# Values in one piece at the end of a period, sums behind the next maxima, and other periods for one broadcast and three loads

**Profiler page.** One profiled execution on the slowest core, in us unless ns is written; L12 is line 12 of the kernel. 1 busy time (PEld: TensorE's weight loads), 2 busy tenths in 40 slices (PEclk: granted clock), 3 DMA queues, 4 the chain that ended last, 5 costly groups with the idle time before them and its releaser, 6 DMA issues.

```text
span 904.2 us, 15455 instructions
## 1 busy us (share of the span) xinstructions
PE 890.0 (98%) x5646; PEld 835.0 (92%) x5646; DVE 507.2 (56%) x1017; ACT 500.6 (55%) x997; POOL 202.4 (22%) x199
## 2 busy tenths in 40 slices
PE   8989899999999999999999999999999999999998
PEld 6878899999999999999999989999899998999997
DVE  4776874544545536332213688576576576576565
ACT  3566654554545445422232788566576567566665
POOL 9662452434333434211543000000000000000000
PEclk9999899999999999999999999999999999999999
DMA  5775323233233232103310600200200200200001
GB/s 134 191 199 137 100 61 80 73 85 75 54 87 74 67 93 55 54 22 98 122 62 15 235 1 1 70 1 1 70 0 0 70 0 0 70 0 0 36 1 36
DMA packets 52005, 57.09 MB, mean 63 GB/s; under 512 B 25201, under 2 KB 35930, under 8 KB 51946
## 3 DMA queue, kind: packets, MB, share of 16 engines
q1 hardware_dynamic: 51658, 56.10, 22.4%
q10 hardware_dynamic: 288, 0.20, 0.1%
HBM read 37.16 MB, written 9.49 MB: 52 GB/s over the span
## 4 chain that ended last, share of the span: by engine, by line
PE 94%; DVE 3%; ACT 1%; DMA 1%; SPq 1%; issue 1%; DVEq 0%; ACTq 0%
PE M_ps L730 8%; PE M_ps L731 8%; PE M_ps L732 8%; PE S_ps L829 5%; PE S_ps L828 5%; PE S_ps L827 5%; PE O_ps L801 4%; PE O_ps L799 4%; PE O_ps L800 4%; PE M_ps L801 4%; PE M_ps L799 4%; PE M_ps L800 4%; PE S_ps L629 3%; PE T_ps L678 2%; PE T_ps L828 2%; PE T_ps L829 2%
## 5 line engine op out<-in xcount | busy, mean ns | idle before, releaser
L730 PE MATMUL M_ps<-x,w_h 128*128 128x288 f32 x576 | 171.7, 298 | 0.0
L731 PE MATMUL M_ps<-x,w_l 128*128 128x288 f32 x576 | 170.2, 295 | 0.0
L732 PE MATMUL M_ps<-x,w_h 128*128 128x288 f32 x576 | 170.1, 295 | 0.0
L730 PEld LDWEIGHTS M_ps<-x,w_h 128*128 128x128 f32 x576 | 108.8, 189 | 1.6
L731 PEld LDWEIGHTS M_ps<-x,w_l 128*128 128x128 f32 x576 | 108.8, 189 | 0.1
L732 PEld LDWEIGHTS M_ps<-x,w_h 128*128 128x128 f32 x576 | 108.6, 189 | 0.0
L1211 ACT ACTIVATE away<-rest 128x384 f32<-128x384 f32 x96 | 50.5, 526 | 98.9 <-DVE rest L1006 98.9
L863 DVE TENSOR_REDUCE neg_max<-S_ps 128x1 fp32r<-128x192 f32 (+4 forms) x160 | 71.1, 482 | 58.2 <-PE S_ps L629 57.9
L1317 POOL TENSOR_TENSOR h_l<-h_f,h_h 128x288 fp32r<-128x288 f32 x48 | 39.3, 819 | 226.0 <-ACT h_h L1144 226.0
L1116 ACT ACTIVATE pt_h<-T_ps 128x448 fp32r<-128x448 f32 (+1 forms) x88 | 44.2, 502 | 78.8 <-PE T_ps L679 77.9
L928 DVE TENSOR_TENSOR m_tmp<-M_ps,m_tmp 128x288 f32<-128x288 f32 x48 | 21.9, 457 | 116.0 <-PE M_ps L732 115.8
(11 more groups left out here) (138 smaller groups left out, 2278.6 us busy)
## 6 DMA issues: line engine op xcount, KB each, us to landing
qk_hl<-qk_hm SPq DMA_DIRECT2D x64, 144.0 KB, 2.5
qk_raw<-qT SPq DMA_DIRECT2D x32, 144.0 KB, 2.9
qk_raw<-kT SPq DMA_DIRECT2D x32, 144.0 KB, 3.4
w_raw<-w SPq DMA_DIRECT2D x12, 384.0 KB, 4.6
y_d<-y_out SPq DMA_DIRECT2D x32, 144.0 KB, 1.8
y_raw<-y_d SPq DMA_DIRECT2D x6, 768.0 KB, 4.9
out<-o_out SPq DMA_DIRECT2D x17, 256.0 KB, 2.1
win_raw<-w_in SPq DMA_DIRECT2D x16, 256.0 KB, 6.9
```

The costliest lines, as they stand in the source:

```text
L730: mm(o, w_h, x_h, start=k == 0, stop=False)
L731: mm(o, w_l, x_h, start=False, stop=False)
L732: last = mm(o, w_h, x_l, start=False, stop=k == KM - 1)
```

**Starting point.**

- time, median of 3: 901.82 us
- profiled execution: 906.03 us, span 904.2 us
- TensorE busy: 890.0 us, 98% of the span
- VectorE busy: 507.2 us, 56%
- ScalarE busy: 500.6 us, 55%
- GpSimd busy: 202.4 us, 22%
- chain that ended last: PE 94%, DVE 3%, ACT 1%, DMA 1%
- mean granted TensorE clock: 0.994

**Computes.**

```python
scores = where(block_i >= block_j, scale * q @ k.T, -1e9)
attn = exp(scores - max(scores)); attn /= sum(attn) + 1e-9
x = (attn @ v), heads side by side          # 2304 tokens x 512
h = max(x @ w1, x @ w2, x @ w3)             # 768 wide
y = h @ w_out                               # 512
g = (y @ w_in) * cos(y @ w_in)              # 2048 wide
out = g @ w_out2                            # 2304 x 512
```

**Patch.** In bare periods TensorE issues all four pieces of the values after the maxima's turn `m`; VectorE does `sums` of the head before (lag 3 and no longer 2) behind the maxima `s1` and `s0`, and not at its list's end; its steps `x1` to `x4`, which do nothing for these heads, leave the list. The broadcast of the first pair's inverses that goes through DRAM is issued in period 12, right behind its store, and not first in period 13. Of the weights' loads of periods 11 and 12 the last of 11 goes to 12, and the last three of 12 go to 13.

```diff
--- before.py
+++ after.py
@@ -87,19 +87,20 @@
 
 LAG = {"x1": 1, "x2": 1, "x3": 1, "x4": 1, "vA": 2, "vB": 2, "vC": 2, "vD": 2, "take": 2, "sum": 2, "inv": 3, "inv_out": 3,
        "inv_in": 4, "norm0": 5, "norm1": 4, "norm_high": 4, "norm_low": 4, "split": -1, "load": -1, "load_v": 0, "split_v": 1,
-       "sums": 2, "inverse": 3, "spread": 3, "norm": 3, "high_soon": 3, "low_soon": 3}
+       "sums": 3, "inverse": 3, "spread": 3, "norm": 3, "high_soon": 3, "low_soon": 3, "inv_soon": 3}
 
 
 TURNED = H
 SOON = TURNED - 1
+NEXT = TURNED + 1
 SQUARE = 32
 LAG = {"full": LAG, "bare": LAG}
 PE_PERIOD = {
-    "bare": ["s1", "s0", "x1", "vA", "x2", "s4", "x3", "x4", "vB", "m", "vC", "vD"],
+    "bare": ["s1", "s0", "x1", "x2", "s4", "x3", "x4", "m", "vA", "vB", "vC", "vD"],
     "full": ["vA", "s1", "vB", "s0", "x1", "x2", "vC", "vD", "G1", "x3", "s4", "G3", "x4", "m", "G2"],
 }
 DVE_PERIOD = {
-    "bare": ["s1", "s0", "s4", "inverse", "spread", "norm", "norm_low", "W1", "low_soon", "x1", "x2", "x3", "x4", "W2", "sums"],
+    "bare": ["s1", "s0", "sums", "s4", "inverse", "spread", "norm", "norm_low", "W1", "W2", "low_soon"],
     "full": ["s0", "inv", "norm1", "norm0", "x1", "s1", "norm_low", "G1", "x2", "s4", "x3", "G3", "W1", "G2",
              "x4", "W2"],
     "end": ["inv", "G1", "norm1", "norm0", "norm_low", "G3", "G2"],
@@ -115,7 +116,7 @@
 }
 SP_PERIOD = {
     "bare": ["load", "copy_k", "W1", "copy_q", "W2", "load_v"],
-    "full": ["inv_in", "load", "G1", "sum", "inv_out", "copy_q", "W1", "load_v", "W2", "copy_k", "G3", "m", "G2"],
+    "full": ["inv_in", "load", "G1", "sum", "inv_out", "inv_soon", "copy_q", "W1", "load_v", "W2", "copy_k", "G3", "m", "G2"],
 }
 
 G_SLOTS = [0] * 11 + [5, 5, 5, 6, 5, 5, 5, 5] + [6, 5, 6, 5, 6, 5, 6, 5] + [6, 5, 6, 5, 5, 5, 5, 5, 5]
@@ -143,8 +144,8 @@
 
 W_SPLIT = {9: (0, 1, 2), 10: (3,), 11: (4, 5, 6, 7, 8, 9), 12: (10, 11, 12, 13, 14, 15, 16),
            13: (17, 18, 19, 20, 21, 22, 23)}
-W_LOADS = {3: (0,), 4: (1,), 5: (2,), 6: (3,), 7: (4,), 8: (5,), 9: (6, 7), 10: (8, 9), 11: (10, 11, 12, 13),
-           12: (14, 15, 16, 17)}
+W_LOADS = {3: (0,), 4: (1,), 5: (2,), 6: (3,), 7: (4,), 8: (5,), 9: (6, 7), 10: (8, 9), 11: (10, 11, 12),
+           12: (13, 14), 13: (15, 16, 17)}
 assert len(PIECES) == N_IN + KF2
 
 W_IN_SPLIT = [6 + 2 * i for i in range(N_IN - N_P1)]
@@ -530,7 +531,7 @@
                     sum_in(n)
                 elif name == "inv_out" and n % 2 and n >= TURNED:
                     inv_out(n)
-                elif name == "inv_in" and n % 2 and n >= TURNED:
+                elif (name == "inv_in" and n % 2 and n > NEXT) or (name == "inv_soon" and n == NEXT):
                     inv_in(n)
                 elif name == "weights":
                     load_wide(n)
```

**Estimate beforehand.** The prediction took TensorE, busy for 98% of the span, to bound the kernel. Its terms, -3.3 - 1.5 + 2.1 = -2.7 us, led from 901.8 to 899.1 us, 8 in 10 between 895.0 and 903.5 us.

**Effect.** The edit cost 0.71% of the run time.

The changed kernel is slower: 908.57 us (907.51 to 910.21, 6 runs) against 902.74 us (900.44 to 905.53, 6 runs) for the kernel before beside it, a ratio of 1.0071 with a 95% interval of 1.0055 to 1.0088. Timed once more on another occasion it took 906.52 us (904.44 to 909.35, 6 runs) against 901.68 us, 1.0047 (1.0030 to 1.0063). The forecast was 899.1 us.

A forecast was written before the change was run, and what follows sets the result against it.

The forecast's parts named there:

- The period without groups: In each of seven ordinary periods without groups, 0.2 to 0.4 us of new TensorE idle time; 2.1 us lost in the sum.
- The wait behind the splits: At the weights' splits on VectorE, the values' 2.18 us wait should vanish; 3.3 us gained, clock included.
- The copy of the keys: Keys' copy, 6.62 us behind four weights' loads: two loads leave its way, against a broadcast and queue stall; 1.5 us gained.
- The strongest way to the other side: Tile 4 and the maxima's turn wait 0.9 us per period, keys' copy delayed 1 us: 905.0 us; slower given 0.15.

**Why the prediction was wrong.**

The main cause of the outcome: with all values behind the maxima's turn, TensorE's list had too little to run beside VectorE's reductions, and its period without groups went from 6.04 to 6.67 us, seven times in a row, 4.4 us. With TensorE's list filled again (the third turned step ahead of tile 4's scores, the values' first piece ahead of the turn) and all else of the change kept, the period was 6.08 us and the time that of the kernel before (ratio 1.0003, 0.9982 to 1.0023). The forecast was a gain of 2.7 us, made of 2.1 us lost here, 3.3 us gained at the weights' splits and 1.5 us gained at the copy of the keys. The loss was twice as large, and neither gain shows in the times at equal clock: among runs at a clock of 1.000 the changed kernel was 4.1 us slower (904.82 against 900.70 us), about the loss of these periods alone.

**The period without groups, forecast at 0.2 to 0.4 us of new waits.** The mechanism was named rightly and its size was off. The prediction named both waits, tile 4 for the maxima and the turn for tile 4's maximum behind the sums, but put the two together at 0.2 to 0.4 us; they measured 0.42 and 0.25 us, 0.67 us, and nearly all of it came on top of the period, since TensorE had hardly a wait to absorb them (0.8 us in seven periods before, 4.7 us after). The term of 2.1 us should have been 4.4 (3.1 by the slowest trace of the kernel before). The chain measured afterwards is scores 0.27, maxima 1.40, sums 0.79, tile 4's maximum 0.77, turn 0.46, values 2.87, which with the gaps between make 6.70 us; none of them overlaps another. It could have been summed roughly beforehand: in the trace before, the same steps took about 0.3, 1.42, 0.79, 0.76 and 0.54 us, and the values, in three blocks, 1.31, 0.82 and 1.30 us. That is an estimate of 7.2 us, too long because the blocks' ends overlap what follows them, but far above 6.04. The values were laid at the one place where nothing on VectorE waits for them and nothing of VectorE's runs beside them that is needed next.

**The wait behind the splits, forecast to vanish with 3.3 us gained.** This step failed. The sums had waited behind 1.90 us of splits on VectorE, and the values 2.18 us for the sums. The prediction took it that the splits would run beneath the values. They began only behind ScalarE's copy of the turn and its high halves of the same weights, 2.2 us after the turn's start, and ran (2.85 us) past the values' end; the next maxima stood behind them, and tile 4 waited 1.70 us. With only the lists of the bare periods changed it waited 0.74 us, since there none of the splits met GpSimd's cast. The forecast moved one waiter out of the line and overlooked that another stepped into it. By the traces that period, from head 9's turn to head 10's, took 9.58 us before and 7.98 us after, so 1.6 us of the 3.3 did come in these two (and 9.60, 9.55 against 8.00 us in further traces of either list); but the trace before had a clock of 0.90 and 0.82 there, which alone is 1.7 us (0.10 and 0.18 of six microseconds each), and the other two with the old lists had a low clock there as well. So what came was the clock, and the wait stayed. The clock's part of the term, some 1.1 us above the wait itself, is not in every execution: 26 of 82 timed executions of the kernel before had a mean clock of 1.000, so hardly a stretch at the lower level. It was no certain cost that a change could take away.

**The copy of the keys, forecast at 1.5 us gained.** This step failed too. The wait of 2.95 us for the copy, and the clock of 0.57 behind it, were those of the one trace that the prediction had. In six other traces with the old loads and their order in the queue TensorE waited 1.0 to 1.7 us for this copy; in the five with the moved loads and the early broadcast 2.0, 2.1, 2.1, 2.8 and 1.5 us. So the move did not shorten the wait; the queue stood 1.70 us for the store of the inverses, and by these few traces that cost more than the loads taken away gave back. In the time neither shows: with the broadcast and the loads moved and nothing else the ratio was 0.9996 (0.9974 to 1.0018), and at a clock of 1.000 the moved loads and broadcast took 901.07 against 900.56 us with the old lists of the bare periods, 904.82 against 904.77 us with the new lists.

**The strongest way to the other side** was the right one, waits of tile 4 and the turn in each period. It was priced at 905.0 us, though its own terms (seven times 0.9 us, 1 us for the copy, less 3.3 us for the splits) add up to 905.8 us, and the kernel took 908.57 and 906.52 us in two comparisons, 904.82 us where the clock was full. That its price lies close to the last figure is partly luck: it had 6.3 us of waits for a measured 4.7, against a gain at the splits that did not come. It should have been the main case.

**The parts of the change.** TensorE's new list alone was 1.11% slower than the kernel before and VectorE's alone 1.97%, both together 0.5 to 0.7%. With the old VectorE list the maxima wait for the sums and these for the values' end (1.05 us of wait per period); with the old TensorE list the values' first piece waits 1.69 us for sums that now come late. The two halves belong together, and each alone cost more than both.

Two things stay open. One is the last 0.5 us of the 4.4. The other is whether the change alters how often the clock holds: 3 of 12 runs of the changed kernel had a mean clock of 1.000, against 26 of 82 of the kernel before and 6 of 12 with only the lists of the bare periods changed, and with so few runs that shows no difference. It matters for the 1 to 2 us by which the medians differ more than the runs at full clock.

**What to carry to other kernels.**

When two in-order engines hand work back and forth inside a period, write the closed chain of hand-overs out with its durations before reordering: each long block of the bound engine should stand where the other engine is working on what comes next, and a block moved to where nobody needs the time leaves the engine idle elsewhere. Here two moves in one list, 1.31 us of values and one turned step back under the two reductions, were worth 4 us (6.67 to 6.08 us in each of seven periods). A wait behind a burst of work in an in-order list passes to whoever stands behind the burst next. Spreading three splits over three periods cut the longest such wait from 2.2 to 1.2 us with the old lists, though all such waits together stayed at 4.0 us (3.0 and 4.4 in two traces without it) and no gain in time is shown (0.9988, 0.9975 to 1.0001), and from 1.1 to 0.6 us with the filled list. A gain of 0.3% (ratio 0.9969, 0.9955 to 0.9983) came from filling the list, spreading the splits, and issuing a ready copy ahead of bulk loads in its queue, together.

**What the runs showed of the hardware that was not expected.**

The mean granted clock of this one-core kernel differed between executions of the same program, from 1.000 to 0.992, and the time with it, from 900.2 to 909.0 us. Each step of 0.002 went with roughly 1.5 us. Of 82 executions of the kernel before 26 had 1.000, and of ten more that were timed apart two.

The same wait of TensorE lost the clock in one execution and not in another. Behind the wait of 1.70 us at the splits the changed kernel kept 1.00, and in its second trace, behind 1.72 us at the same place, it fell to 0.89 and 0.83. Behind the wait for the copy of the keys it fell within the next 12 us in the traces with waits of 1.5, 1.6, 2.0, 2.1, 2.1, 2.8 and 2.95 us, but not in those with 1.0, 1.1, 1.3, 1.3 and 1.7 us. The price of a wait of about 2 us of TensorE is therefore a spread of prices, and one trace shows one draw of it.

Spreading the splits seems to make the full clock more frequent: it was held in nine of twelve executions with the old lists (against 10 of 35 beside them) and in 11 of 23 with the filled list (against 3 of 24 with the splits in one period, timed in other comparisons; twelve of the 23 also had the copy of the keys moved). With the old lists the shortest time was no better (900.71 against 900.21 us). That the shorter waits are the reason is likely and not shown.

A VectorE split of 128x512 in float32 took 0.68 to 0.69 us alone, and 1.63 to 1.66 us in the five traces in which GpSimd's cast of 64x1152 had started before it; the cast then took 1.14 to 1.20 us. In four traces in which the split had started first, it kept its 0.68 to 0.69 us and the cast took 1.18 to 1.67 us. Which of two engines starts first by a tenth of a microsecond moved TensorE's wait by 1 us.
